# Where the first MLP's first sums, the last conversions of the attention's output, one low part and the last output rows stand in the order of work

## What was changed

1. On PE, `up` takes a range of contraction slices. Slices 0 and 1 of step 0 go ahead of the first products of unit 7, slices 0 and 1 of step 1 ahead of the last transpose of probabilities; slices 2 and 3 of both follow where `up` of steps 0 and 1 was.
2. The last two conversions to high parts of `X` on ACT go from behind step 1 into it, ahead of its Ln and Exp (`rational_seed`). On PE, `down` of step 0 waits for all of `X` ahead of its third output block, no longer ahead of the first.
3. In the first pair of token blocks 1 and 2 of the second MLP, DVE makes the low part of `T4` behind the sum `n15`, not ahead of it.
4. The last product for the last 128 output rows is made in two halves of 256 columns: the left one goes on in `y_bank[3]`, the right one is summed apart in `a_bank`. ACT copies both halves of `y_bank[3]`, DVE adds the right half of `a_bank`, and the two halves are stored by two transfers, issued by SP and by ACT.

```diff
+        LAST_ROWS = out_rows[1, TB * 256 - P:TB * 256, :]
...
# SP
-            for i in range(4):
+            for i in range(3):
                 store(TB - 1, i)
-            for x in out_stored:
+            sp.wait_ge(out_taken[1], 2 * TB)
+            sp.dma_start(LAST_ROWS[:, 0:HALF], outs[3][:, 0:HALF]).then_inc(out_stored[3], 16)
+            for x in out_stored[0:3]:
                 sp.wait_ge(x, 16 * TB)
+            sp.wait_ge(out_stored[3], 16 * (TB + 1))
...
# PE
-            def up(t, f, s):
-                if t == 0:
+            def up(t, f, s, kts=range(KT)):
+                if t == 0 and kts[0] == 0:
                     pe.wait_ge(w_hi, f + 1)
                     pe.wait_ge(w_lo, f + 1)
...
-                for kt in range(KT):
+                for kt in kts:
...
-                last.then_inc(h_ready, 1)
+                if kts[-1] == KT - 1:
+                    last.then_inc(h_ready, 1)
...
             def down(f, s, blk, js=range(4)):
-                if s == 0:
-                    pe.wait_ge(x_hi, X_ALL)
-                    pe.wait_ge(x_lo, X_ALL)
                 pe.wait_ge(g_hi, s + 1)
                 pe.wait_ge(g_lo, s + 1)
                 slot = f % 2
                 for j in js:
+                    if s == 0 and j == 2:
+                        pe.wait_ge(x_hi, X_ALL)
+                        pe.wait_ge(x_lo, X_ALL)
...
-                             W[:, 1, f, HI, :], W[:, 1, f, LO, :], f == 0, f == FT - 1)
+                             W[:, 1, f, HI, :], W[:, 1, f, LO, :], f == 0, f == FT - 1 or (q, j) == (ALL_PAIRS - 1, 3))
+
+            def last_part(q):
+                for o, c, fresh in ((y_bank[3], slice(0, HALF), False), (a_bank, slice(HALF, N), True)):
+                    three(o[:, c], G2[q % 2][:, HI, 1, 3 * P:], G2[q % 2][:, LO, 1, 3 * P:], W[:, 1, FT - 1, HI, c],
+                          W[:, 1, FT - 1, LO, c], fresh, True, skip=True).then_inc(y_last, 1)
...
                 for j, i in parts:
+                    if (q, j, i) == (ALL_PAIRS - 1, 3, 1):
+                        last_part(q)
+                        continue
...
             values(u - 1, NQ - 1)
+            pe.wait_ge(s_taken, 2 * ALL)
+            pe.wait_ge(x_hi, 2 * (UNITS - 2))
+            pe.wait_ge(x_lo, 2 * (UNITS - 2))
+            up(0, 0, 0, range(2))
             values(u, 0)
             for n in range(NQ - T_LAG, NQ):
+                if n == NQ - 1:
+                    up(0, 1, 1, range(2))
                 transpose_probs(u, n)
                 if n == NQ - T_LAG:
                     values(u, 1)
             transpose_sinks(u, TQ_bank)
             pe.wait_ge(x_hi, X_FIRST)
             pe.wait_ge(x_lo, X_FIRST)
-            pe.wait_ge(s_taken, 2 * ALL)
-            step(0, 0, 0)
-            step(0, 1, 1)
+            up(0, 0, 0, range(2, KT))
+            up(0, 1, 1, range(2, KT))
             for kb in range(2, NQ):
                 values(u, kb)
...
# ACT, step
                 if not (s == 0):
                     g_high((f - 1) % FT, s - 1)
+                if s == 1:
+                    for i, part in enumerate(X_LAST_PARTS[1:]):
+                        act.wait_ge(o_ready, 2 * UNITS - 1 + i)
+                        x_high(UNITS - 1, *part)
                 rational_seed(f, s)
...
             step(0, 0, 0)
             step(0, 1, 1)
-            for i, part in enumerate(X_LAST_PARTS[1:]):
-                act.wait_ge(o_ready, 2 * u + i + 1)
-                x_high(u, *part)
...
-            for i in (1, 3):
-                act.wait_ge(out_stored[i], 16 * (TB - 1))
-                act.wait_ge(y_last, i + 1)
-                sc.activation(outs[i][:, :], y_bank[i][:, :], ACT.Copy).then_inc(out_taken[1], 1)
+            act.wait_ge(out_stored[1], 16 * (TB - 1))
+            act.wait_ge(y_last, 2)
+            sc.activation(outs[1][:, :], y_bank[1][:, :], ACT.Copy).then_inc(out_taken[1], 1)
+            act.wait_ge(out_stored[3], 16 * (TB - 1))
+            act.wait_ge(y_last, 4)
+            sc.activation(outs[3][:, HALF:], y_bank[3][:, HALF:], ACT.Copy).then_inc(last_copied, 1)
+            sc.activation(outs[3][:, 0:HALF], y_bank[3][:, 0:HALF], ACT.Copy).then_inc(out_taken[1], 1)
+            act.wait_ge(out_taken[0], 2 * TB + 1)
+            act.dma_start(LAST_ROWS[:, HALF:], outs[3][:, HALF:]).then_inc(out_stored[3], 16)
...
# DVE, pair_step
-                if t and p == 0:
-                    xs_low(t, T4)
                 if q == 0:
                     quotient(FT - 1, LAST + FT - 1)
                 dve.wait_ge(p5_done, q + 1)
                 ve.tensor_tensor(n15[:, :], b_bank[:, 0:HALF], p1[:, :], ALU.add).then_inc(n15_ready, 1)
+                if t and p == 0:
+                    xs_low(t, T4)
...
# DVE, behind the last two copies
+            dve.wait_ge(y_last, 5)
+            dve.wait_ge(c11_used, ALL_PAIRS)
+            dve.wait_ge(last_copied, 1)
+            ve.tensor_tensor(outs[3][:, HALF:], outs[3][:, HALF:], a_bank[:, HALF:], ALU.add).then_inc(out_taken[0], 1)
```

More of the change, by code:

```diff
@@ L290, in attention_and_two_mlps @@
         y_last = sem("y_last")
+        last_copied = sem("last_copied")
         out_taken = [sem("out_taken0"), sem("out_taken1")]
```

## The computation

```python
# q, k, v: (2, 8, 768, 64)    w_in, w2_in: (512, 2048)    w_out, w2_out: (2048, 512)    all float32
scores = q @ k^T / sqrt(64)
keep   = (key < 4) or (0 <= query - key < 128)       # 4 sink keys and a window of 128
x = softmax(where(keep, scores, -1e9)) @ v           # per head; rows are then (batch, position): (1536, 512)
h = x @ w_in
x = (P(h) / (Q(h) + 1e-6)) @ w_out                   # P = a0 + a1 h + a2 h^2 + a3 h^3;  Q = 1 + |b0| |h| + |b1| h^2
h = x @ w2_in
return (h * sigmoid(1.702 * h)) @ w2_out             # (1536, 512)
```

## The kernel as it stood

| | before |
|---|---|
| time, median of 3 runs | 645.12 us (643.28 to 645.68) |
| time of the profiled execution | 644.43 us |
| span of the profiled execution | 642.3 us |
| PE busy | 631.9 us (98%) |
| PEld busy | 546.9 us (85%) |
| DVE busy | 480.3 us (75%) |
| ACT busy | 425.2 us (66%) |
| POOL busy | 366.2 us (57%) |
| mean granted clock of PE | 0.996 of full speed |

### Profiler output for the unedited kernel

How to read it: one execution, slowest core, us unless ns; L and a number is a source line. 1 busy time by engine, 2 the same in 40 slices (tenths; PEclk the granted TensorE clock), 3 DMA queues, 4 the chain that set the end, 5 groups by cost and what they waited for, 6 DMA issues and landing times. The chain is left out here.

```text
span 642.3 us, 10779 instructions
## 1 busy us (share of the span) xinstructions
PE 631.9 (98%) x3712; PEld 546.9 (85%) x3712; DVE 480.3 (75%) x961; ACT 425.2 (66%) x820; POOL 366.2 (57%) x406
## 2 busy tenths in 40 slices
PE   8999999999999999999999999999999999999997
PEld 6788888878888888888888888989888999899996
DVE  7889988688888888888888885476764686744443
ACT  5898989788886766667879976454544455443431
POOL 6667756544440000000137778999988899978740
PEclk9899999999999999999999999999999999999999
DMA  6734343133331000001111122121213121222101
GB/s 153 177 76 97 86 103 105 34 99 98 99 99 33 1 1 1 0 2 33 34 50 50 50 66 83 34 66 34 65 34 132 34 66 34 66 99 66 34 0 66
DMA packets 81430, 39.50 MB, mean 62 GB/s; under 512 B 42848, under 2 KB 75616, under 8 KB 81376
## 3 DMA queue, kind: packets, MB, share of 16 engines
q1 hardware_dynamic: 79744, 38.42, 21.4%
q10 hardware_dynamic: 1632, 0.39, 0.3%
HBM read 35.13 MB, written 3.15 MB: 60 GB/s over the span
## 5 line engine op out<-in xcount | busy, mean ns | idle before, releaser
L492 POOL TENSOR_TENSOR W<-wo_st,W 128x512 fp32r<-128x512 f32 x16 | 20.8, 1302 | 143.7 <-ACT W L1060 143.7
L617 PE MATMUL bank<-XS,WR 128*128 128x256 f32 x336 | 95.2, 283 | 0.4 <-DVE n L1372 0.4
L619 PE MATMUL bank<-XS,WR 128*128 128x256 f32 x336 | 95.0, 283 | 0.0
L618 PE MATMUL bank<-XS,WR 128*128 128x256 f32 x336 | 95.0, 283 | 0.0
L617 PE MATMUL bank<-G,W 128*128 128x512 f32 x192 | 74.8, 390 | 0.9 <-ACT X L942 0.9
L617 PE MATMUL bank<-W,G 128*128 128x512 f32 x192 | 75.2, 392 | 0.0
L618 PE MATMUL bank<-W,G 128*128 128x512 f32 x192 | 75.2, 392 | 0.0
L617 PE MATMUL bank<-X,W 128*128 128x512 f32 x192 | 74.8, 390 | 0.0
L618 PE MATMUL bank<-G,W 128*128 128x512 f32 x192 | 74.7, 389 | 0.0
L619 PE MATMUL bank<-X,W 128*128 128x512 f32 x192 | 74.7, 389 | 0.0
L618 PE MATMUL bank<-X,W 128*128 128x512 f32 x192 | 74.7, 389 | 0.0
(11 more groups left out here) (146 smaller groups left out, 1823.0 us busy)
## 6 DMA issues: line engine op xcount, KB each, us to landing
stage<-in_moe_w_in_dram SPq DMA_DIRECT2D x64, 256.0 KB, 2.8
stage<-in_moe_w_out_dram SPq DMA_DIRECT2D x16, 256.0 KB, 3.0
wo_st<-in_moe_w_out_dram SPq DMA_DIRECT2D x16, 256.0 KB, 2.5
q_nat<-in_q_dram SPq DMA_DIRECT2D x48, 64.0 KB, 2.2
v_nat<-in_v_dram SPq DMA_DIRECT2D x16, 192.0 KB, 2.9
k_nat<-in_k_dram SPq DMA_DIRECT2D x42, 64.0 KB, 2.2
out_dram<-out SPq DMA_DIRECT2D x6, 256.0 KB, 3.4
out_dram<-h SPq DMA_DIRECT2D x3, 256.0 KB, 3.2
```

The lines of the kernel that those rows point to most:

```text
L492: g.tensor_tensor(W[:, 1, f, LO, :], wo_st[:, f % 2, :], W[:, 1, f, HI, :].bitcast(F32), ALU.subtract).then_inc(wo_lo, 1)
L617: pe.matmul(o, wh, mh, start=start, stop=False, skip_group_check=skip)
L618: pe.matmul(o, wh, ml, start=False, stop=False, skip_group_check=skip)
L619: return pe.matmul(o, wl, mh, start=False, stop=stop, skip_group_check=skip)
```

## Timing with the edit

The kernel needs nearly the same time, 0.4% less.

| | before | after |
|---|---|---|
| time, median of 8 runs each | 644.40 us (643.28 to 645.68) | 641.53 us (640.52 to 644.48) |
| ratio, 95% interval | | 0.996 (0.9946 to 0.9975) |
| time of the profiled execution | 644.43 us | 641.39 us |
| span of the profiled execution | 642.3 us | 639.6 us |
| PE busy | 631.9 us | 631.0 us |

The kernel became faster by 2.87 us, 0.45% (95% interval 0.25% to 0.54%). The medians here are those of 8 runs side by side; the 645.12 us given further up was the median of the first three.

The account below looks back on a forecast made before the run. The prediction took PE, busy for 631.9 of 642.3 us, to bound the kernel. Its terms, 1.4 + 0.4 + 0.4 = 2.2 us, led from 645.12 to 642.9 us, 8 times in 10 between 641.6 and 644.4.

Parts of the forecast that it names:

- the transition: From unit 7's first product to the first `down`: early `up` and earlier conversions of X win 1.4 us.
- the forecast's way to a slower kernel: ACT's conversions inside step 1 delay Exp and DVE's chain, PE waits in `down`; with a late-landing added store, 646 us.
- making the low part of T4 later: In the second MLP: removes PE's two waits for n15, winning 0.4 us.
- the tail: Last output rows: halved copies overlap the last matmuls, stores are issued some 0.3 us earlier, each carrying half; 0.4 us won.
- The sum: Whole kernel: 1.4 + 0.4 + 0.4 = 2.2 us won, from 645.12 to 642.9 us.
- Within 0.5%: Whole kernel: the outcome that its time changes by no more than 0.5%, given a chance of 0.79.

## Looking back

### Why the kernel became 2.9 us faster, and which step of the prediction was off

**The main cause** is that `down` of the first MLP's step 0 starts 1.46 us earlier (counted from the last matmuls of unit 6), since it is no longer held by the last conversions of the attention's output X. In the kernel before, `down` at 132.05 us came right behind them, at 131.19 + 0.76 = 131.95 us:

```profile
131.19 0.76 DVE L1236 TENSOR_TENSOR X<-bank,X 128x256 fp32r<-128x256 f32 x2 [1.00 <-ACT X L942]
```

With the conversions and the wait for them put back, and all else of the change in place, PE filled its two short stops, then stood still for 2.56 us, and `down` started 0.29 us later than in the kernel before: none of the 1.46 us was left. That kernel took 644.78 us against 644.46 us before, ratio 1.0005 (0.9985 to 1.0024). Its time alone says too much, as it holds a fall of TensorE's clock behind the long stop, 1.60 us in the profiled execution, against the 1.15 us that the other two parts still won. With the early `up` alone undone the kernel took 642.34 us and kept 1.13 of the 1.45 us that are won at the start of the second MLP. So the early `up` adds 0.3 us, and only because nothing else holds `down`: work that is moved into an earlier stop wins nothing as long as the next meeting point has a fixed time.

**That the transition wins 1.4 us, with G's low part as the new limit and 0.8 us of waiting left** (forecast: `down` near 130.6 us): right. It was 130.52 us, behind an idle time of 0.80 us, and 1.46 us were won. G's low part itself came 0.25 us later than before, counted from the last matmuls of unit 6; the forecast had some 0.3 us. The gain then stays, as both kernels take 5.44 us per step and PE waits in none of the remaining ones: 1.45 us are still there at the second MLP. That the conversions inside step 1 would hold up the chain of ACT and DVE, the forecast's way to a slower kernel, did not happen: `down` of step 1 came without a wait.

**That making the low part of T4 later wins 0.4 us** was the term that was mis-sized, by half: it won 0.92 us. The mechanism was right, both waits are gone. The step that failed took the 0.20 us that the profile lists for each wait as its price. The rows of the kernel before show what is missing. This is its timeline of PE at the first of the two waits:

```profile
467.36 0.28 PE L617 MATMUL bank<-XS,WR 128*128 128x256 f32 x1
467.48 0.28 PE L618 MATMUL bank<-XS,WR 128*128 128x256 f32 x1
467.60 0.28 PE L619 MATMUL bank<-XS,WR 128*128 128x256 f32 x1
468.08 0.39 PE L617 MATMUL bank<-XS,WR 128*128 128x256 f32 x1 [0.20 <-DVE n L1372]
468.30 0.28 PE L618 MATMUL bank<-XS,WR 128*128 128x256 f32 x1
468.42 0.28 PE L619 MATMUL bank<-XS,WR 128*128 128x256 f32 x1
```

Matmuls start 0.12 us apart and are shown 0.28 us long. Across the stop two starts lie 0.48 us apart, 0.36 too much, and the next two 0.22 us, 0.10 too much: 0.46 us for a stop that is listed as 0.20 us. With this part of the change alone put back, the listed waits of 0.20 us came back and the later matmuls stood 0.46 and then another 0.48 us later. Of the 0.36 us, 0.20 us are the listed idle time, and 0.16 us are the part of a matmul's shown length (0.28 us against a spacing of 0.12 us) that lies under the next matmul in dense work and under nothing at a stop. The Trainium skill, "TensorE: Matmul & The Clock Gate", section "Single matmul latency", puts the time of a single bf16 matmul at a constant, some 166 ns at full clock, plus one cycle per column. The lengths shown in this trace come within 11 ns of that (283 ns for 256 columns and 390 ns for 512, so 107 ns for 256 columns and 176 ns fixed), but the profile models the ends of matmuls, so this is no independent measurement; what is measured is the starts.

**That the tail wins 0.4 us** was too much; it won 0.23 us in the comparison of the two traces and 0.21 us with the whole rows put back. The forecast had the stores issued 0.3 us earlier. The left half's copy ended 1.27 us behind the first matmul of the last part, and before the whole copy ended at 1.54 us. But the right half's store, the last, was issued only at 1.58 us. The overlap is the step that failed: ACT's copy of the right half ended at 636.75 us, 0.12 us behind PE's last matmul, and DVE's addition stood behind both (636.89 to 637.31 us), so it overlapped no matmul. What is left is the smaller transfer, 1.7 to 1.8 us to landing and not 2.0.

**The sum** was 2.2 us, the traces show 2.68 us between the spans, the medians 2.87 us. The 0.2 us between these two are within the noise of the medians (the interval of the ratio stands for 1.6 to 3.5 us); no cause was looked for. The forecast's 642.9 us also started from 645.12 us, the median of three runs, where eight gave 644.40 us; from there its sum leads to 642.2 us, and the measured terms to 641.7 us. The measured median of 641.53 us lies 0.07 us below the lower end of the range that was given. "Within 0.5%" was right, with 0.45%; that is close to the bound, and the interval of the ratio reaches 0.54%, so some luck is in it. The errors of the two smaller terms also partly offset each other: 0.5 us too little and 0.2 us too much.

### What to carry to other kernels

Ask of each filled stop which meeting point comes next and what sets its time; only what makes that point earlier counts, here two conversions and the place of one wait. Price a stop of TensorE from start to start against the spacing in dense work, not by the idle time in the listing: in short matmuls a stop listed as 0.20 us cost 0.46 us. A final output split in two can win little when the second half gets an extra operation before its store: here 0.2 us.

### What the runs showed of the hardware that was not expected

- **Behind a stop of 2.56 us TensorE's clock fell; behind stops of 0.80, 0.88 and 1.46 us at the same place it did not.** These are single profiled executions of different orders of work. Behind the first the granted clock was 0.50, the 1.2 GHz level, for some 3.4 us, which cost 1.60 us. Five of that kernel's ten executions had a higher mean clock, so the fall may not come each time. So a stop can cost more than its length, and gathering short stops into a long one may cost the clock. The Trainium skill, "TensorE: Matmul & The Clock Gate", section "HAM oscillation — how this bites in real kernels", describes the same pattern, a wait that puts the engine back to half rate, in a kernel that waits for transfers; in this case the wait was one for another engine.
- **The clock also falls early in the attention, in some executions only.** In the kernel before, PE was busy for 2.78 of the 4.00 us from 16 to 20 us and the granted clock was 0.59 in the next 4 us. In the run in which only the wait for X stood ahead of the first output block it was busy for 3.01 of these 4.00 us and the clock stayed at 1.00. Yet it also stayed at 1.00 in the run with only the conversions put back, where PE was busy for 2.68 of these 4.00 us, so the busy time of this stretch does not tell which execution has the fall. In the five traces with it the last matmuls of unit 6 came at 114.24 to 114.97 us, in the three without it at 112.98 to 113.36 us. A microsecond between two single executions of this kernel thus says nothing about a change behind it, which is why starts are counted from these matmuls here.
- **The same DVE operation of 128x512 elements took 1.44 us ahead of `n15` and 0.87 us behind it**, in both of the places where the change moved it; the other low parts of its kind took 1.22 us. Additions on POOL into WR ran beside it all the time in both orders, 0.89 us of it beside the one of 128x512 elements ahead of `n15` and 0.32 us behind; whether that is the cause was not tried. It matters, since with 0.87 us `n15` would have come some 0.5 us earlier, and PE, which started 0.36 us late there, would by this estimate not have waited.
